# Inputs of the recurrence loaded in seven parts, and an off-diagonal block copied by ScalarE instead of by DMA

## What was changed

EA's load is cut into four ranges of columns, issued at the groups A2, B3, B1 and C2 once TensorE has finished the group; they belong to the buffer that was set free at the end of the period before. LA's is cut into three, at A1, A3 and C3 of the period after its buffer was set free. All parts of a tile count on the same semaphore, so that its readers wait for the whole tile. The two transfers from QO to QX become two copies by ScalarE at the group C2, behind the VectorE operation that makes the block.

```diff
--- before.py
+++ after.py
@@ -53,6 +53,8 @@
 IN_BANKS = ("z", "xt", "u", "h", "x2_first", "x2", "v", "qk", "turn", "av", "out")
 UNITS = 2 * NT
 HEAD = 10
+EA_PARTS = {"A2": (0, 4 * C), "B3": (4 * C, 8 * C), "B1": (8 * C, 8 * C + 3 * TOK // 2), "C2": (8 * C + 3 * TOK // 2, EA_COLS)}
+LA_PARTS = {"A1": (0, 4 * C), "A3": (4 * C, 8 * C), "C3": (8 * C, 12 * C)}
 BESIDE_MIXING = (32, 27, 22)
 
 
@@ -345,7 +347,7 @@
             return PB[banks[2 * h] // 2][:, :, 0:w // 2]
 
         ea_in, la_in = [sem(f"ea_in{j}") for j in range(EA_DEPTH)], [sem(f"la_in{j}") for j in range(2)]
-        qx_in = [sem(f"qx_in{j}") for j in range(3)]
+        qx_made = sem("qx_made")
         vt_in = [sem(f"vt_in{j}") for j in range(VT_DEPTH)]
         consts_in, masks_in, x_in = sem("consts_in"), sem("masks_in"), sem("x_in")
         uv_in, w1_in, w2_in, wvg_in, wqk_in, rest_in = (sem(name) for name in ("uv_in", "w1_in", "w2_in", "wvg_in",
@@ -445,11 +447,13 @@
 
         @block.sync
         def _(sp):
-            def load_ea(n):
-                sp.dma_start(at(EA, n)[:], t["ea"][n]).then_inc(ea_in[n % EA_DEPTH], 16)
-
-            def load_la(n):
-                sp.dma_start(at(LA, n)[:], t["la"][n]).then_inc(la_in[n % 2], 16)
+            def load_ea(n, *groups):
+                for lo, hi in (EA_PARTS[x] for x in groups or EA_PARTS):
+                    sp.dma_start(at(EA, n)[:, lo:hi], t["ea"][n][:, lo:hi]).then_inc(ea_in[n % EA_DEPTH], 16)
+
+            def load_la(n, *groups):
+                for lo, hi in (LA_PARTS[x] for x in groups or LA_PARTS):
+                    sp.dma_start(at(LA, n)[:, lo:hi], t["la"][n][:, lo:hi]).then_inc(la_in[n % 2], 16)
 
             def load_vt(n):
                 sp.dma_start(at(VT, n)[:], t["vt"][n]).then_inc(vt_in[n % VT_DEPTH], 16)
@@ -474,7 +478,7 @@
             for what, i, *args in ORDER:
                 if what == "bk":
                     n = i + LEAD["bk"]
-                    if n + EA_DEPTH < N:
+                    if n == 0:
                         sp.wait_ge(scaled, n + 1)
                         sp.wait_ge(bk_made, 2 * n + 2)
                         load_ea(n + EA_DEPTH)
@@ -496,12 +500,6 @@
                     sp.dma_start(tie[:], t["cst"][:, P:P + E * E]).then_inc(rest_in, 16)
                     sp.dma_start(WO[:], t["wo"].rearrange("(j p) n -> p j n", p=P)).then_inc(rest_in, 16)
                 elif what in ("C2", "C4"):
-                    n = chunk_of("s3", i)
-                    if "s3" in members_of(what, i):
-                        taken(sp, "s3", n)
-                        for p in range(2):
-                            sp.dma_start(gt(at(QX, n)[half(1 - p), :])[:, :, 0:HC],
-                                         ug(at(QO, n))[half(p), 1, :, 0:HC]).then_inc(qx_in[n % 3], 16)
                     n = chunk_of("ST", i)
                     if "ST" in members_of(what, i) and n + VT_DEPTH < N:
                         taken(sp, "ST", n)
@@ -515,9 +513,18 @@
                             lo = (4 * (m ^ u) + 2 * u) * D
                             sp.dma_start(x_dram[b, j * C:(j + 1) * C, lo:lo + 2 * D],
                                          at(XO, n)[half(m), u * 2 * D:(u + 1) * 2 * D]).then_inc(stored[n % 2], 16)
-                    if n + 2 < N:
-                        load_la(n + 2)
-                elif what == "xs":
+                if what in EA_PARTS and 1 <= i + LEAD["bk"] - 1 < N - EA_DEPTH:
+                    n = i + LEAD["bk"] - 1
+                    is_full(sp, what, i)
+                    sp.wait_ge(scaled, n + 1)
+                    sp.wait_ge(bk_made, 2 * n + 2)
+                    load_ea(n + EA_DEPTH, what)
+                if what in LA_PARTS and chunk_of("o3", i - 1) is not None and chunk_of("o3", i - 1) + 2 < N:
+                    n = chunk_of("o3", i - 1)
+                    is_full(sp, what, i)
+                    taken(sp, "o3", n)
+                    load_la(n + 2, what)
+                if what == "xs":
                     s = args[0]
                     for j in range(2):
                         sp.wait_ge(stored[j], 64 * ((i * NC + 2 * s) // 2 + 1))
@@ -574,7 +581,7 @@
 
             def make_den(n):
                 taken(pool, "s1", n)
-                pool.wait_ge(ea_in[n % EA_DEPTH], 16 * (n // EA_DEPTH) + 16)
+                pool.wait_ge(ea_in[n % EA_DEPTH], 64 * (n // EA_DEPTH) + 64)
                 aligned = at(PT, n)[:].rearrange("p (w g d) -> p w g d", w=3, g=2)[:, 0:3:2]
                 nc.gpsimd.tensor_tensor(DEN[:].rearrange("p (g u d) -> p u g d", g=2, u=2), aligned, tok(n, 0).rearrange("p (g u d) -> p u g d", g=2, u=2), ALU.mult).then_inc(den_made, 1)
                 pool.wait_ge(scanned, n + 1)
@@ -664,6 +671,12 @@
                         keys(chunk_of("s2", n), n, ps)
                     if "s1" in members_of(what, n):
                         decays(chunk_of("s1", n), what, n, ps)
+                elif what == "C2" and "s3" in members_of("C2", n):
+                    m = chunk_of("s3", n)
+                    partly_out(act, 2 + ("ST" in members_of("C2", n)), "C2", n)
+                    for p in range(2):
+                        nc.scalar.copy(gt(at(QX, m)[half(1 - p), :])[:, :, 0:HC], ug(at(QO, m))[half(p), 1, :, 0:HC]
+                                       ).then_inc(qx_made, 1)
                 elif what == "C3":
                     is_full(act, "C3", n)
                     ps = PB[PLACE["C3", n][0]]
@@ -737,7 +750,7 @@
             def scan(n):
                 if n >= 2:
                     dve.wait_ge(ended, n - 1)
-                dve.wait_ge(ea_in[n % EA_DEPTH], 16 * (n // EA_DEPTH) + 16)
+                dve.wait_ge(ea_in[n % EA_DEPTH], 64 * (n // EA_DEPTH) + 64)
                 nc.vector.tensor_tensor_scan(at(Pf, n)[:], ws(n), starts, 0.0, ALU.mult, ALU.add).then_inc(scanned, 1)
                 dve.wait_ge(scanned, n + 1)
                 if n >= AF_DEPTH:
@@ -1040,7 +1053,7 @@
 
             def round6(n, out):
                 taken(pe, "r5", n)
-                pe.wait_ge(qx_in[n % 3], 32 * (n // 3) + 32)
+                pe.wait_ge(qx_made, 2 * n + 2)
                 for g, p, u in HEADS:
                     x = 2 * u + g
                     left = (at(QX, n) if u else at(QO, n))[half(p), g * C:(g + 1) * C]
@@ -1095,7 +1108,7 @@
                 return mm
 
             def attention(n, out):
-                pe.wait_ge(la_in[n % 2], 16 * (n // 2) + 16)
+                pe.wait_ge(la_in[n % 2], 48 * (n // 2) + 48)
                 taken(pe, "o1", n)
                 for x in range(2):
                     for g, p, u in HEADS:
```

## What the kernel has to compute

```python
def _attn_ref(r, k, v, w, a, b):                       # B, H, S, D = 4, 8, 768, 40
    state = np.zeros((B, H, D, D)); y = np.zeros_like(r)
    for t in range(S):
        kt, vt, rt = (k[:, :, t], v[:, :, t], r[:, :, t])
        wt, at, bt = (w[:, :, t], a[:, :, t], b[:, :, t])
        y[:, :, t] = np.einsum('bhd,bhde->bhe', rt, state)
        Sa = np.einsum('bhde,bhe->bhd', state, at)
        state_decay = state * wt[:, :, None, :] - np.einsum('bhd,bhe->bhde', Sa, bt)
        state = state_decay + np.einsum('bhd,bhe->bhde', vt, kt)
    return y
...
    h = xt @ U @ V                                     # mixing over the sequence, rank 32
    u = x + h.transpose(0, 2, 1)
    ch = np.maximum(u @ w_ch1, 0.0) @ w_ch2
    return u + ch
...
    # then 4 experts of causal softmax attention (Hd = 64), the top 2 per token by a gate
    q, k, v = x @ wq[e], x @ wk[e], x @ wv[e]
    scores = scale * (q @ k.transpose(0, 2, 1))        # causal mask, softmax
    ye = a @ v @ wo[e]
    out += mask[..., None] * w[:, :, kk:kk + 1] * ye
```

## The kernel as it stood

| | before |
|---|---|
| median of 3 runs | 1097.08 us (1094.0 to 1101.86) |
| profiled execution: time, span | 1103.9 us, 1102.0 us |
| TensorE matmul busy | 979.4 us (89%) |
| VectorE busy | 581.6 us (53%) |
| ScalarE busy | 362.4 us (33%) |
| GpSimd busy | 264.2 us (24%) |
| granted TensorE clock, mean | 0.941 |
| bytes moved by DMA | 69.71 MB, 61930 packets |

### Profiler output for the unedited kernel

The page is one execution under the profiler, slowest core; times in us unless marked ns, Lnnn a source line. Parts: engine busy times, 40 slices in busy tenths (PEclk is TensorE's granted clock), DMA queues, the critical chain, the costliest instruction groups (busy, mean ns, idle before and its releaser), DMA issues. The chain is left out here.

```text
span 1102.0 us, 43333 instructions
## 1 busy us (share of the span) xinstructions
PE 979.4 (89%) x19008; PEld 711.1 (65%) x19008; DVE 581.6 (53%) x1405; ACT 362.4 (33%) x1114; POOL 264.2 (24%) x452
## 2 busy tenths in 40 slices
PE   3767876999999898899999898899999898999987
PEld 2666765566666776666666676666666777555566
DVE  5675665344435897444345977434345875210274
ACT  1332232232112455423122454422113354310165
POOL 3443443122222332122222423111222320000000
PEclk9898688899999899999999999999999898999989
DMA  8233334123412231211221322201110221000000
GB/s 245 77 96 91 89 93 117 43 85 83 121 45 55 83 102 49 59 49 48 65 66 49 90 79 70 60 26 51 60 49 24 52 57 41 21 1 1 0 14 25
DMA packets 61930, 69.71 MB, mean 63 GB/s; under 512 B 33584, under 2 KB 48816, under 8 KB 61744
## 3 DMA queue, kind: packets, MB, share of 16 engines
q1 hardware_dynamic: 61744, 66.94, 21.0%
HBM read 57.47 MB, written 7.86 MB: 59 GB/s over the span
## 5 line engine op out<-in xcount | busy, mean ns | idle before, releaser
L554 POOL TENSOR_TENSOR QI<-QT,masks 128x256 f32<-128x256 f32 x144 | 110.9, 770 | 369.0 <-DVE QT L735 368.7
L735 DVE STREAM_TRANSPOSE QT<-PB 128x256 f32<-128x256 f32 x192 | 83.9, 439 | 77.3 <-PE PB L1047 39.1
L1229 PE MATMUL PB<-uf,W 128*128 128x384 f32 x320 | 113.4, 500 | 0.7 <-issue 0.7
L619 ACT COPY TM<-PB 128x384 f32<-128x384 f32 x96 | 45.9, 478 | 206.5 <-DVE EW L870 118.0
L1261 PE MATMUL PB<-work,W 128*128 128x384 f32 x320 | 109.5, 493 | 0.0
L1006 PE MATMUL PB<-TM,QI 64*64 64x96 f32 x2304 | 88.6, 270 | 16.8 <-DVE UP L798 5.8
L1006 PEld LDWEIGHTS PB<-TM,QI 64*64 64x64 f32 x2304 | 61.7, 145 | 45.1 <-issue 30.4
L1229 PEld LDWEIGHTS PB<-uf,W 128*128 128x128 f32 x320 | 58.5, 191 | 47.2 <-issue 13.6
L571 POOL TENSOR_TENSOR BK<-EA,INV 128x160 f32<-128x160 f32 x96 | 50.2, 543 | 141.0 <-DVE INV L752 141.0
L1261 PEld LDWEIGHTS PB<-work,W 128*128 128x128 f32 x320 | 58.9, 190 | 37.4
L935 DVE TENSOR_SCALAR work<-PB 128x384 f32<-128x384 f32 x40 | 22.3, 558 | 108.2 <-PE PB L1236 54.2
(11 more groups left out here) (148 smaller groups left out, 2014.8 us busy)
## 6 DMA issues: line engine op xcount, KB each, us to landing
EA<-ea_dram SPq DMA_DIRECT2D x48, 498.0 KB, 3.7
LA<-la_dram SPq DMA_DIRECT2D x48, 384.0 KB, 3.4
VT<-vt_dram SPq DMA_DIRECT2D x48, 80.0 KB, 2.2
x_mid_dram<-XO SPq DMA_DIRECT2D x192, 20.0 KB, 1.9
xs<-x_mid_dram SPq DMA_DIRECT2D x24, 160.0 KB, 3.4
out_dram<-work SPq DMA_DIRECT2D x24, 160.0 KB, 2.2
W<-w_dram SPq DMA_DIRECT2D x7, 320.0 KB, 4.2
QX<-QO SPq DMA_DIRECT2D x96, 16.0 KB, 1.9
```

The lines of the kernel that those rows point to most:

```text
L554: nc.gpsimd.tensor_tensor(gt(QI[j][:]), gt(QT[j][:]), (eye if j == 1 else twice).unsqueeze(1).to_broadcast([P, 4, C]), ALU.add).then_inc(q ...
L735: freed(nc.vector.transpose(ug(QT[j]), pair(ps, 0, TM)[:, :, :, 0:C]), group, i)
L1229: mm = nc.tensor.matmul(b_[:, j, 0:HW], W1[:, f, lo:lo + P], uf[:, f, j * HW:(j + 1) * HW], start=(f == 0 and m % 2 == 0), stop=(f == 1 an ...
```

## Timing with the edit

Change in run time: +1.1%.

| | before | changed |
|---|---|---|
| median (12 runs each) | 1096.42 us (1086.85 to 1105.69) | 1108.44 us (1102.32 to 1115.23) |
| ratio | | 1.0112, 95% interval 1.0075 to 1.0149 |
| profiled execution's span | 1102.0 us | 1107.5 us |
| TensorE matmul busy | 979.4 us | 978.3 us |
| ScalarE busy | 362.4 us | 385.7 us |

The change costs 12 us. The two traces stand only 5.5 us apart, because the profiled execution of the kernel before (1103.9 us) lay 7 us above its median. Measured again, in four runs, the ratio was 1.0112 a second time.

The account below looks back on a forecast made before the run. The prediction took TensorE, busy for 89% of the span, to bound the kernel. From 1097 us it took off 14 us of waits and added 2 us for the copies: 1085 us, range 1072 to 1098.

Parts of the forecast that it names:

- 14 us gained: TensorE's waits: 10 us back from 60 to 200 us and some 4 us in later stretches, by spreading the input loads.
- 2 us paid: ScalarE's 96 new copies, some 220 ns each, 21 us in all, mostly off the path; a tenth was charged.
- SyncE's three more issues per period have room: SyncE's queue: the three issues added per period were taken to fit, with no cost charged.
- nothing but the stalls hangs on the loads: Whole kernel: apart from TensorE's waits without a releaser, nothing that the loads feed was said to wait long.
- The stretch that I read: 60 to 200 us, the recurrence with nothing beside it; TensorE was busy only 102 of 140 us.
- half of 20.9 us of waits without a releaser: Four groups of TensorE waits from 60 to 200 us, nine waits; about half, 10 us, was expected back.
- 4 us more: Later stretches, after 200 us: the same waits, fewer there, were expected to give back some 4 us.
- bursts hold the stalls up: TensorE's waits from 60 to 200 us: code coming through DMA was said to stand behind bursts of input loads.
- the other waits are for code: TensorE's waits without a releaser were read as waits for the program's code, 2.49 MB in 152 DMA packets.
- 70 to 160 KB: The size forecast for the parts of the loads, same bytes in all, spread over the period.

## Looking back

### Why the prediction was wrong

I forecast 1085 us, by 14 us gained and 2 us paid; the kernel got slower, 1108.4 against 1096.4 us. The main cause is a new wait that the forecast did not have: the third part of LA lands after TensorE needs it. TensorE waited 9.6 us for it in eight waits in one trace and 7.1 us in seven in another, and 1.2 and 1.3 us more in the last chunk, where the profile names no releaser; it never waited for LA in the kernel before. With that one part issued some 10 us earlier, and all else of the change kept, the kernel took 1095.3 us.

**The step that failed** is the sentence that SyncE's three more issues per period have room, together with the thought that nothing but the stalls hangs on the loads. SyncE did have room on average: its issues take 328 us of 1107, after 300 us before. But its queue is one order. Where mixing or attention runs beside the recurrence, C3 is the last group of a period, and LA's reader, A3, comes in the next one behind A1, A2 and one piece of mixing or attention, 4.1 us later at the longest wait. The last part of LA goes out there behind four stores (3.1 us to issue), a load that waits until the stores have landed, VT and a part of EA (up to 1.8 us to issue). SyncE came to it 4.5 us after it could have gone, and the part took 2.3 us to land. Before, the whole of LA had been issued 14 us or more ahead of its use in every chunk past the second. I read how long transfers and issues take, not how far each load stands ahead of its reader once moved. The stretch that I read, the recurrence alone, has another order, with C3 in the middle of the period, and there the parts still land 6 to 11 us early; all the waits come after 250 us, all but one where attention runs beside.

The cause was shown from several sides. With the part issued at the same group by ScalarE, past SyncE's queue, no wait for LA was left; that kernel took 1101.2 us, and while it still lost 6 us, TensorE's waits for ScalarE's copies behind the issues were 5.3 us longer. With the part one group earlier and ahead of VT and EA in the queue, 2.3 us were left, 3.7 us with the last chunk's (1098.1 us). With two more transfers in front of it, those of QX, the waits grew to 24.5 us and the time to 1130.1 us. All seven parts at the old moments took 1097.6 us, so neither their number nor their size costs.

In "DMA: Bandwidth & Descriptors" of the Trainium skill, section "Anatomy of one DMA — SWDGE (gpsimd) path", which describes transfers issued by GpSimd, semaphore waits happen on the issuing sequencer before dispatch, and each transfer has a fixed cost of about 2 us whatever its size. The trace agrees for SyncE's transfers as far as it can show this: SyncE stood in its own order at waits for other work, and parts of 128 KB of LA took a median of 2.5 us to land where the whole 384 KB took 3.4. So a third of the bytes buys back less than 1 us of the lead that it gives up.

**The gain** was mis-sized, and its rows were read too uniformly. I expected half of 20.9 us of waits without a releaser, and 4 us more. Those were nine waits of 1.7 to 5 us (2 to 5 us are the longest of each group), and the longest, 5.0 us, was the wait for a load, xs, that landed 0.09 us before TensorE went on. All such waits from 60 to 200 us were 28.0 us before and 24.9 us in the changed kernel's trace. Taking nearly all loads of EA and LA away, far more than spreading them, left 18.6 us and made the kernel 6 us faster, so 14 us was never there. The reading that bursts hold the stalls up was right for a third of them, by one trace of each. (The parts are of 120 to 128 KB, not of 70 to 160 KB; nothing hangs on it.)

That the other waits are for code was a guess, and the kept traces bear it out by their timing, though no run moved the code. In the trace before, 28 packets of the code queue arrive from 60 to 200 us. All 14 waits without a releaser other than the one for xs, 23 us in sum, end 1.2 to 1.6 us after one of them is complete. With the loads taken out, 15 of the 17 waits do, 15.4 us in sum. The packets themselves took a median of 1.17 us, and 0.98 us with the loads taken out. What these waits hang on, besides the third that goes with the loads, was not tried. In the Trainium skill, "Runtime: NRT & Kernel Launch", section "Instruction fetch mechanics", code comes in blocks of 16 KiB through a DMA queue of the sequencer; 2.49 MB in 152 packets, 16.4 KB each, agree with that. The page has the fetch mostly hidden; if these waits are fetches, half of the 28 blocks in this stretch were not.

**The copies** were priced closely: 243 ns each, 23.3 us of ScalarE, off the path. Alone they gave 1097.1 us, a ratio of 1.0006, against 2 us that I charged; that is inside the noise. What I missed is that the transfers which they replace were not free once loads stood behind them: with the parts at their late places, the copies save about 22 us (1130.1 against 1108.4).

**What stays open** is the exact sum. The waits for LA in the changed kernel, with the last chunk's, are 8 to 11 us, and the loss is 12 us. With LA's three parts alone put into the kernel before, 18.5 us of waits go with 26 us lost, and in the 1130 us kernel 25.9 us of waits with 33 us. The clock makes up for part of the difference. In the 1130 us kernel, the change with QX still moved by SyncE, the granted clock fell during a wait of 3.42 us, and the 16 matmuls on LA behind it took 0.71 us at 0.50 of full speed (1.2 GHz); after a wait of 2.78 us in the changed kernel they took 0.46 us at 1.00 (2.4 GHz). The mean granted clock of whole executions was 0.933 in the 1130 us kernel against 0.949 in the kernel before beside it, 0.941 against 0.952 with LA's parts alone, and 0.945 against 0.949 in the changed kernel. Over 78 runs of the kernel before, an execution is some 4 to 5 us longer for each 0.01 of mean clock that it lacks. An estimate from these numbers gives the clock 6 to 8 us, 4 to 6 us and 2 us. That closes the sum of the 1130 us kernel and leaves up to 4 us unexplained in the others. What lowered the clock was not tested.

### What to carry to other kernels

Before a load is moved or cut, write down for every reader how far ahead of it the last piece is issued, in every order of the program and above all in the densest stretch, and count everything that stands ahead of it in the issuing engine's order, waits included: a spare queue on average says nothing of a deadline. A load that is 14 us early needs no smoothing; and what smoothing could bring at most is found by leaving the loads out, here 6 us. A wait for which the profile names no releaser can still be a wait for a load: compare its end with the landings. A change that is worth nothing alone, such as two small transfers turned into copies, can be worth 20 us where it clears the queue in front of a load with a deadline.

### What the runs showed of the hardware that I had not expected

SyncE's issues do not take a fixed time: the issue of EA's fourth part, 122 KB, right behind VT's, took 1.84 us in the changed kernel and 0.36 us in the one with QX by DMA, at the same chunk, and four stores of 20 KB took 3 us. The waits of TensorE without a releaser remain at 18.6 us of 140 with EA and LA not loaded, the DMA engines busy for 0.12 of that stretch in place of 0.34. And 230 of 247 such waits, in this stretch of all 13 traces, end 1.1 to 1.7 us after a packet of the code queue is complete, against 15 of the 260 waits that have a releaser.
